# Two staging places for summed down weights, and stores ahead of loads in the queue

## The edit

The diff makes two sets of places for the summed down weights, by the unit's parity: odd units keep sum (and low part, in place of the sum) and high part in two parts of `xT`, even units in a third part of `xT` and in the tiles of the ELU network, which become one tile. The store's semaphore is doubled to match, so that a unit's sums wait for the stores of the unit two before. On SyncE a step issues its stores first (sums of the unit before, down blocks, up blocks), then its loads. POOL makes the down sums ahead of the down weights' low parts instead of behind them. VectorE's split of the sums moves from ahead of the evictions to between the fourth and the fifth.

```diff
--- before.py
+++ after.py
@@ -210,7 +210,8 @@
         c21 = sb("c21", [P, HTOK], f32)
         c22 = sb("c22", [P, HTOK], f32)
         c12 = [sb(f"c12_{s}", [P, HTOK], f32) for s in range(2)]
-        elu = {n: sb(f"elu{n}", [P, HTOK], f32) for n in (E11, E22, E21, E12)}
+        elu_all = sb("elu_all", [P, 4 * HTOK], f32)
+        elu = {n: elu_all[:, (n - 1) * HTOK:n * HTOK] for n in (E11, E22, E21, E12)}
         acc = [sb(f"acc{s}", [P, GT, DM], f32) for s in range(2)]
 
         psum = ctx.enter_context(nc.psum_tensor("psum", [P, 8 * BLK], f32))
@@ -275,9 +276,15 @@
             first = Y + 2 * ((7 * SEVENS[n] + q) % 2)
             return bank(first, 2).rearrange("p (m w) -> p m w", m=2)[:, :, 0:HTOK]
 
-        def s2_part(k):
-
+        def s2_sum(n):
+
+            k = 0 if n % 2 else 2
             return xT[:, 0:4, k * W2_BLK:(k + 1) * W2_BLK]
+
+        def s2_hi(n):
+            if n % 2:
+                return xT[:, 0:4, W2_BLK:2 * W2_BLK]
+            return elu_all[:, 0:4 * W2_BLK].rearrange("p (j d) -> p j d", j=4)
 
         def x_op(n, o):
             s = (7 * PHASE[n] + o) % XSLOTS
@@ -369,7 +376,7 @@
         s2_made = sem("s2_made")
         s2_hi_s = sem("s2_hi_s")
         s2_lo_s = sem("s2_lo_s")
-        s2_kept = sem("s2_kept")
+        s2_kept = [sem(f"s2_kept_{s}") for s in range(2)]
         gate_t = sem("gate_t")
         gate_copied = sem("gate_copied")
         gate_kept = sem("gate_kept")
@@ -569,9 +576,9 @@
             def keep_s2(n):
                 sp.wait_ge(s2_hi_s, n + 1)
                 sp.wait_ge(s2_lo_s, n + 1)
-                for v_ in range(2):
+                for v_, part in enumerate((s2_hi(n), s2_sum(n))):
                     sp.dma_start(kept_w2[n, :, v_, 3 * W2_BLK:].rearrange("p (j d) -> p j d", j=4),
-                                 s2_part(1 + v_)).then_inc(s2_kept, 16)
+                                 part).then_inc(s2_kept[n % 2], 16)
 
             def keep_gates():
                 sp.wait_ge(gate_copied, 1)
@@ -610,7 +617,7 @@
                 else:
                     sp.wait_ge(seven_done, 7 * (SEVENS[n] - 1) + W2_FREE[j])
                 sp.wait_ge(w2_kept[m % 2], 16 * (m // 2 + 1))
-                sp.wait_ge(s2_kept, 32 * (m + 1))
+                sp.wait_ge(s2_kept[m % 2], 32 * (m // 2 + 1))
                 sp.dma_start(w2_blocks(*W2_PLACE[j]).rearrange("p (v d) -> p v d", v=2).bitcast(f32),
                              kept_w2[m, :, :, j0 * W2_BLK:j1 * W2_BLK]).then_inc(w2_back[j], 16)
 
@@ -666,6 +673,14 @@
             done = []
             for u in range(-1, U):
                 n = u + 1
+                if 1 <= u <= U_M:
+                    keep_s2(u - 1)
+                if 0 <= u < U_M:
+                    keep_w2(u)
+                if n < U_M:
+                    keep_w1(n)
+                if u == KEEP_GATES_AT:
+                    keep_gates()
                 if is_fast(n) and (n - FIRST[PHASE[n]]) % U_E == 0:
                     load_gates(n)
                 if own_w1(u + 3) and make_s_at(u + 3) == u:
@@ -676,14 +691,6 @@
                     load_w1(u + 2)
                 if u >= 0 and n < U and not is_fast(n):
                     load_w2(n)
-                if n < U_M:
-                    keep_w1(n)
-                if 0 <= u < U_M:
-                    keep_w2(u)
-                if 1 <= u <= U_M:
-                    keep_s2(u - 1)
-                if u == KEEP_GATES_AT:
-                    keep_gates()
                 if first_fast(n + 1):
                     for j in range(3):
                         load_back_w1(n + 1, j)
@@ -794,13 +801,12 @@
 
                 a11, a12 = w2_raw[:, 1, 0:W2_BLK], w2_raw[:, 0, 0:W2_BLK]
                 a21, a22 = w2_raw[:, 1, W2_BLK:DM], w2_raw[:, 0, W2_BLK:DM]
-                s4, s1, s3, s2 = [s2_part(0)[:, j, :] for j in range(4)]
+                s4, s1, s3, s2 = [s2_sum(n)[:, j, :] for j in range(4)]
                 pool.wait_ge(w2_in, 16 * (n + 1))
                 if n == 0:
                     pool.wait_ge(x_lo, 7)
                     pool.wait_ge(logit_t, 2)
-                wait(pool, s2_hi_s, n)
-                wait(pool, s2_lo_s, n)
+                wait(pool, s2_kept[n % 2], 32 * (n // 2))
                 pool.tensor_tensor(s1, a21, a22, ALU.add).then_inc(s2_made, 1)
                 pool.tensor_tensor(s3, a11, a21, ALU.subtract).then_inc(s2_made, 1)
                 pool.wait_ge(s2_made, 4 * n + 1)
@@ -902,10 +908,10 @@
                 if v_ == 0:
 
                     split_s_lo(n)
+                if v_ < U_M:
+                    make_s2(v_)
                 if v_ < U and not is_fast(v_):
                     split_w2_lo(v_)
-                if v_ < U_M:
-                    make_s2(v_)
                 if own_w1(n):
                     split_s_lo(n)
                 i, done, sums = combine_at(u)
@@ -1384,8 +1390,8 @@
 
             def split_s2(n):
                 act.wait_ge(s2_made, 4 * n + 4)
-                wait(act, s2_kept, 32 * n)
-                act.activation(s2_part(1).bitcast(f32r), s2_part(0), ACT.Copy).then_inc(s2_hi_s, 1)
+                wait(act, s2_kept[n % 2], 32 * (n // 2))
+                act.activation(s2_hi(n).bitcast(f32r), s2_sum(n), ACT.Copy).then_inc(s2_hi_s, 1)
 
             def gate_copy():
                 act.wait_ge(gate_t, 1)
@@ -1458,7 +1464,8 @@
             def y_copy(j):
                 act.wait_ge(y_t, j + 1)
                 if j == 0:
-                    act.wait_ge(s2_kept, 32 * U_M)
+                    act.wait_ge(s2_kept[0], 32 * (U_M // 2))
+                    act.wait_ge(s2_kept[1], 32 * (U_M // 2))
                 t0 = j * P
                 act.activation(xT[:, :, t0:t0 + P], bank(AUX).rearrange("p (c n) -> p c n", c=DC), ACT.Copy)\
                     .then_inc(y_copied, 1)
@@ -1661,7 +1668,7 @@
 
             def split_s2(n):
                 dve.wait_ge(s2_hi_s, n + 1)
-                dve.tensor_tensor(s2_part(2).bitcast(f32r), s2_part(0), s2_part(1), ALU.subtract).then_inc(s2_lo_s, 1)
+                dve.tensor_tensor(s2_sum(n).bitcast(f32r), s2_sum(n), s2_hi(n), ALU.subtract).then_inc(s2_lo_s, 1)
 
             def gate(n, g):
 
@@ -1675,6 +1682,7 @@
                     dve.wait_ge(c_made, 5 * n + {G22: C22, G21: C21, G12: C12}[g])
                 wait(dve, sevens_lo, 7 * (b - 1) + {G11: T_T2, G22: T_T1, G21: T_T3, G12: T_T4}[g] + 1)
                 if first_fast(n):
+                    dve.wait_ge(s2_kept[0], 32 * (U_M // 2))
                     wait(dve, elu_g, 4 * ELU_INDEX[n])
                     wait(dve, h_lo_s, 4 * (SIXES[n] - 1) + H11)
                 dve.wait_ge(gate_back[kk], 16 * (b // U_E + 1))
@@ -1894,8 +1902,6 @@
                     make_c22(0)
                 if own_w1(n + 1) or n + 1 == 1:
                     split_w1_a(n + 1)
-                if 0 <= u < U_M:
-                    split_s2(u)
                 if u >= 0 and is_elu(u):
                     elu_sum(u, E12, c12[u % 2][:, :], c12[u % 2][:, :])
                     evict(u, 0)
@@ -1950,6 +1956,8 @@
                         split_x(*x)
                     if is_elu(n):
                         elu_sum(n, E22, c22[:, :], c22[:, :])
+                if 0 <= u < U_M:
+                    split_s2(u)
                 if u >= 0:
                     evict(u, 4)
                 if more:
```

## What the kernel has to compute

```python
logits = x @ w_gate
P = np.exp(logits - logits.max())
for _ in range(8):                       # Sinkhorn
    P /= P.sum(1, keepdims=True) + 1e-09
    P /= P.sum(0, keepdims=True) + 1e-09
    P *= N / E
for e in range(E):                       # E = 8, N = 2304
    h = np.maximum(x @ w1[e], 0.0)       # 512 -> 1024
    out += P[:, e:e + 1] * (h @ w2[e])   # 1024 -> 512
```

## The kernel as it stood

| | before |
|---|---|
| median time | 2190.4 us |
| profiled execution | 2189.13 us, span 2187.3 us, granted clock 0.968 |
| TensorE, VectorE, POOL, ACT busy | 93%, 73%, 68%, 38% |
| 200 to 790 us: TensorE busy, granted clock, DMA | 502.0 of 590 us, 0.92, share 0.67 at 233 GB/s |
| 800 to 1200 us: the same | 393.0 of 400 us, 1.00, share 0.75 at 252 GB/s |
| 250 to 760 us, TensorE (L1150) waits for VectorE's evictions (L1815) | 74.3 us in 25 times |
| same stretch, ACT (L1388) waits for the store of the sums | 122.1 us in 25 times |
| near 500 us, start and us: ACT L1366, VectorE L1656, ACT L1372, ACT L1423 | 500.35 0.63; 501.40 0.68; 502.13 1.05; 508.98 0.47 |
| same: VectorE L1741, evictions L1815 | 513.28 0.55; 511.30 2.06 (three) |

### Its profile

The page is one execution under the profiler, slowest core; times in us unless marked ns, Lnnn a source line. Parts: engine busy times, 40 slices in busy tenths (PEclk is TensorE's granted clock), DMA queues, the critical chain, the costliest instruction groups (busy, mean ns, idle before and its releaser), DMA issues. The chain is left out here.

```text
span 2187.3 us, 32380 instructions
## 1 busy us (share of the span) xinstructions
PE 2025.0 (93%) x10993; PEld 1891.5 (86%) x10993; DVE 1594.5 (73%) x2434; ACT 841.9 (38%) x1618; POOL 1484.1 (68%) x1688
## 2 busy tenths in 40 slices
PE   8988888888888899999999989999999999989999
PEld 7877777777767689999999978999999999878898
DVE  5766666555555577878888768878788888778876
ACT  5852243233323232222222246722222222256775
POOL 5666656655556547777777868568777777868753
PEclk9998998999999999999999989999999999989999
DMA  8636676667667576777777731277778777611311
GB/s 159 124 117 250 214 251 234 219 242 246 218 229 251 207 271 213 258 246 256 255 252 254 260 105 59 79 250 257 243 244 269 248 255 267 198 58 59 106 59 58
DMA packets 264015, 439.48 MB, mean 201 GB/s; under 512 B 61898, under 2 KB 136044, under 8 KB 259756
## 3 DMA queue, kind: packets, MB, share of 16 engines
q1 hardware_dynamic: 261676, 434.55, 60.1%
q0 software_dynamic: 864, 2.36, 0.5%
q10 hardware_dynamic: 1312, 0.49, 0.1%
HBM read 315.11 MB, written 122.24 MB: 200 GB/s over the span
## 5 line engine op out<-in xcount | busy, mean ns | idle before, releaser
L1076 PE MATMUL psum<-x_hi_a,w_op 128*128 128x384 f32 x1296 | 442.8, 342 | 28.9 <-DVE c L1767 15.8
L834 POOL TENSOR_TENSOR h_op<-elu,h_op 128x384 fp32r<-128x384 f32 x359 | 362.0, 1025 | 143.1 <-ACT h_op L1406 143.1
L1078 PE MATMUL psum<-x_lo_a,w_op 128*128 128x384 f32 x1296 | 437.8, 338 | 0.0
L1079 PE MATMUL psum<-x_hi_a,w_op 128*128 128x384 f32 x1296 | 437.8, 338 | 0.0
L1406 ACT ACTIVATE h_op<-elu 128x384 fp32r<-128x384 f32 x359 | 184.3, 523 | 565.8 <-POOL elu L829 208.1
L1150 PE MATMUL psum<-w_op,h_op 128*128 128x512 f32 x672 | 282.7, 421 | 83.2 <-DVE acc L1815 80.1
L790 POOL TENSOR_TENSOR w_op<-w_raw,w_op 128x256 fp32r<-128x256 f32 x224 | 176.7, 819 | 201.1 <-ACT w_op L1383 201.1
L1695 DVE TENSOR_TENSOR xT<-psum,xT 128x768 f32<-128x768 f32 x248 | 234.8, 950 | 81.6 <-PE psum L1170 77.6
L1076 PEld LDWEIGHTS psum<-x_hi_a,w_op 128*128 128x128 f32 x1296 | 247.2, 191 | 41.7 <-DVE c L1767 19.1
L1152 PE MATMUL psum<-w_op,h_op 128*128 128x512 f32 x672 | 279.1, 415 | 0.0
L1151 PE MATMUL psum<-w_op,h_op 128*128 128x512 f32 x672 | 278.9, 415 | 0.0
(11 more groups left out here) (166 smaller groups left out, 4308.6 us busy)
## 6 DMA issues: line engine op xcount, KB each, us to landing
w_op<-kept_w SPq DMA_DIRECT2D x256, 512.0 KB, 4.9
w_op<-kept_w SPq DMA_DIRECT2D x128, 768.0 KB, 5.5
kept_w<-w_op SPq DMA_DIRECT2D x32, 1792.0 KB, 5.9
w_raw<-in_moe_w_dram SPq DMA_DIRECT2D x64, 512.0 KB, 4.1
kept_w<-xT SPq DMA_DIRECT2D x64, 512.0 KB, 9.2
kept_w<-w_op SPq DMA_DIRECT2D x32, 768.0 KB, 7.6
w_raw<-in_moe_w_in_dram SPq DMA_DIRECT2D x24, 512.0 KB, 3.4
w_raw<-in_moe_w_out_dram SPq DMA_DIRECT2D x24, 512.0 KB, 3.7
```

Of the source, the lines that this page charges most:

```text
L834: pool.tensor_tensor(lo, seven_raw(q), hi.bitcast(f32), ALU.subtract).then_inc(sevens_lo, 1)
L1076: pe.matmul(d, wh[:, w, c, :], xh[:, c, :], start=(first and c == 0), stop=False, skip_group_check=more)
L1078: pe.matmul(d, wh[:, w, c, :], xl[:, c, :], start=False, stop=False, skip_group_check=more)
L1079: mm = pe.matmul(d, wl[:, w, c, :], xh[:, c, :], start=False, stop=(c == 1), skip_group_check=more)
```

## On the chip

Change in run time: +4.1%.

The changed kernel takes 2280.4 us (median of four, 2277.55 to 2282.87) against 2190.2 us before: a ratio of 1.0412, 95% interval 1.0394 to 1.0431, 90 us slower.

What follows compares the result with a forecast made beforehand. The prediction took the first pass's 32 units to be bound by a ring from VectorE's split through stores and up load, 21.6 us against about 20.1; 1.5 us x 31 made it about 45 us slower, 2235 us, range 2175 to 2280.

Steps and rivals of the forecast that it cites:

- The old ring through the staging area: First pass, before the change: stores, ACT, DVE and POOL work bound a unit at 20 us; the change cuts it.
- The load stands behind all stores, and the queue serves in order: SyncE's queue: loads follow all stores; the up-weight load already lands 6.9 us after issue, 1.4 us after the last store.
- the new ring: First pass, changed kernel: from VectorE's split through stores, up load, POOL, ACT and back to the split, 21.6 us a unit.
- The chain from the load's landing to the split's end: Part of the forecast loop: POOL's up sums, ACT's copies, ReLU, VectorE's low part, eviction, split and signals, 8.5 us.
- The load lands 13.15 us after the split: SyncE's queue after VectorE's split: stores take 11.75 us, then the load of up weights 1.4 us.
- The other side: Stores move at 380 GB/s, load lands within 7 us of split's end, about 2080 us; faster by over 0.2%: 0.22.
- TensorE's stalls stay: First pass, TensorE: its stalls of 80 us were to remain after the change.

## Looking back

### Why the prediction had the sign and missed the size

The prediction was 2235 us (2175 to 2280), 45 us slower; the kernel took 2280.4 us, 90 us slower.

The main cause: SyncE, which issues all transfers of this pass, was made to issue the loads of a step behind its stores, and the last of those stores, that of the up blocks, waits for POOL's sixteenth and last operation of the unit. So each unit's load starts only when POOL is done with the unit before, and POOL starts only when the load has landed: 13.2 us of POOL, 0.5 us of issue, 9.8 us until POOL goes on, 23.5 us in a unit where TensorE needs 15.4. (Over the whole pass a unit takes 23.2 us, against 20.1 before, and 31 times 3.0 us is 94.) Putting the up store alone behind the loads took the kernel from 2280.4 to 2153.5 us, below the kernel before.

- *The old ring through the staging area (the store of the sums, ACT's copy, VectorE's split, POOL's sums and low parts: 20 us a unit) is cut.* Right for the waits it named (ACT and POOL no longer wait for that store in the changed kernel). But two places don't cut it: with the loads put back ahead of the stores the kernel took 2244.1 us and POOL waited 197.6 us for the store of the sums, which still went out one step late and behind the up store. It was only hidden by the longer ring.
- *The load stands behind all stores, and the queue serves in order.* Right. The load landed 9.5 us after its issue (median) where it had taken 6.9. The Trainium skill has this in "DMA: Bandwidth & Descriptors", section "Queues, rings and completion order": each DMA engine takes descriptors in ring order. By that rule, the trace agrees: the up store lands 7.6 us after its issue (median), and the load issued 0.44 us after it lands only behind its 1.8 MB.
- *The stores wait for VectorE's split, and the new ring runs from there: 21.6 us.* This is the step that failed. It treated the three stores as one burst that VectorE's split releases. In one unit of the changed kernel the split (its end at 530.64) releases only the store of the sums at 530.71. The down store at 531.97 and the up store at 535.11 each go out right behind operations of POOL (ends at 531.94 and 535.04), and SyncE holds the load back meanwhile. With the store of the sums moved behind the loads, which takes VectorE's split out of their way, the kernel didn't get faster but took 2307.6 us. The prediction's sum had 2.9 us of POOL (the up sums); the ring holds 13.2 us, since POOL's other twelve operations stand between the landing and the up store. The chain from the load's landing to the split's end was sized right (8.5 us, and 521.8 to 530.64 is 8.8), but it isn't what the load waits for.
- *The load lands 13.15 us after the split.* Close by accident: 530.64 to 545.3 is 14.7 us, made of another chain: 4.4 us until POOL is done, 0.5 us of issue and 9.8 us to POOL's next start.
- *Where VectorE's split stands was given no price.* It costs 52 us: with the split back ahead of the evictions and all else changed, 2228.2 us. The late split sends the store of the sums out 4.4 us (median) ahead of the up store instead of 6.1, and the down store behind it then lands 5.4 us after its issue instead of 3.7. When the up store goes out, the down store has 2.3 us to go instead of 0.9, and the up load lands 9.5 us after its issue instead of 7.8 (medians, 200 to 790 us). So POOL waits 9.5 us a unit for the load instead of 8.3. POOL's own sixteen operations add the rest: 13.2 and 13.6 us in two units against 12.8 with the early split. That isn't the split's own collision with POOL, which is there either way (late it stretches a low part of the down weights from 0.7 to 1.7 us, early the last down sum). It is the low parts of the up sums: 3.1 to 3.6 us against 2.8; in one unit the last of them (1.04 us instead of 0.73) falls beside VectorE operations with two inputs in SBUF. Together it is 23.2 us a unit against 21.6, which is the 52 us.
- *POOL's order was given no price either.* In the kernel before it alone costs 91 us (2282.2 us), by putting 2.8 us of operations from inside a wait to behind it. In the whole change its price can't be read off by itself, since the ring through the load holds all sixteen operations in either order; the whole change with POOL's old order was not tried.
- *The other side, 2080 us, if the load landed within 7 us of the split's end.* It landed in 14.7. But that a ring under TensorE's own pace is worth more than 100 us was right: with the loads ahead and the store of the sums first among the stores the changed kernel took 2047.5 us.
- *TensorE's stalls stay.* Right for the wait for evictions alone: 74.8 us against 74.3, in fewer units. Another 18.7 us went to POOL's low parts, and in all TensorE was idle for 130 of the 590 us from 200 to 790, where it had been 88. The lower clock (0.89 of full against 0.92 in the first pass) goes with the stalls: after a wait of 3.15 us matmuls that had taken 0.39 us took 0.63, at the lower of the two levels (1.2 GHz; granted clock 0.50), for about 3 us.

The parts of the change by themselves, in the kernel before: two places -66 us, POOL's order +91, stores ahead of loads +44. The late split was not tried there alone; on top of the two places it cost 24 (2124.0 to 2147.9). They don't add, as each acts through another ring and the longest sets the time.

### What to carry to other kernels

When transfers of one queue are reordered, write down for each entry which engine's last operation releases it, and follow every one of them: an entry that waits holds all behind it, and the ring that matters is the one through the latest releaser, not the one through the engine just moved. A buffer more shortens but doesn't cut a ring whose store is issued behind something that waits for the ring's own end: here moving the store of the sums from last to first among three stores, with no second buffer, was worth 139 us (2191 to 2052). The second buffer alone was worth 66, and with that order it brought nothing clear (2047.5 us with it). On an engine that waits in each unit, work that could be done during the wait belongs ahead of it.

### What was not expected of the hardware

The queue had more to give than the long stretches of either kernel show: 306 GB/s over 300 us at a share of 0.86, against 231 before and 252 in the later passes, with the loads still landing 4.9 us after issue (median). VectorE's split and POOL's low parts slow each other when they overlap: four low parts took 3.79 to 3.81 us beside the split and 2.78 us without it, and the split 1.77 us against 1.23. In one unit the split is recorded from 528.87 to 530.64 us. Of the four low parts only the third is long (from 529.51, 1.73 us instead of 0.73), and it ends 0.6 us after the split. The Trainium skill, "SBUF — State Buffer", section "SBUF: two separate sides", says that these two engines share a port pair that one instruction holds to its end, a VectorE one with two SBUF inputs among them; by that rule, the trace agrees.
